# Moving one operand subtraction behind two bank additions on VectorE, at the block changes of the first stage

## The edit

At a block change the subtraction `x_lo(n + 1, T3)` moves from its place ahead of `a_c21(s)` and `ab1(s)` to the place behind them, ahead of `a_v(s + 1)`. It happens in steps 7, 15, 23 and 31. No instruction is added or taken away, and the other engines' programs are as before.

```diff
@@ -1461,10 +1461,10 @@
                     x_lo(n + 1, T1)
                 if follows:
                     a_u2(s + 1)
+                a_c21(s)
+                ab1(s)
                 if n < LAST and f == FA - 1:
                     x_lo(n + 1, T3)
-                a_c21(s)
-                ab1(s)
                 if follows:
                     a_v(s + 1)
                 if n < LAST and f == (5 if n < LAST - 1 else 1):
```

## The program it belongs to

```python
scores = q_c @ k_c.T / 8          # 8 x 8 heads, 9 chunks of 64 x 64
x  = softmax(scores) @ v_c        # -> x: 4608 tokens x 512
h  = ((x @ w1) * (x @ w2)) @ w3   # 1024 wide
x  = h @ w_out                    # 4608 x 512
h  = x @ w_in                     # 2048 wide
y  = (max(h, 0) + alpha * min(h, 0)) @ w_out2
```

## Where the time went without the edit

| | before |
|---|---|
| time, median of 3 (lowest to highest) | 1455.12 us (1454.3 to 1457.63) |
| the profiled execution: time, span | 1456.42 us, 1454.6 us |
| mean granted TensorE clock | 0.99 |
| TensorE busy | 1404.4 us, 97% |
| VectorE busy | 797.4 us, 55% |
| ScalarE busy | 432.1 us, 30% |
| GpSimd busy | 267.0 us, 18% |
| TensorE's wait for ab1 (L1419), first stage | 10.2 us in 4 waits, longest 3.1 us |

### Its profile

One profiled execution on the slowest core, in us unless ns is written; L12 is line 12 of the kernel. 1 busy time (PEld: TensorE's weight loads), 2 busy tenths in 40 slices (PEclk: granted clock), 3 DMA queues, 4 the chain that ended last, 5 costly groups with the idle time before them and its releaser, 6 DMA issues.

```text
span 1454.6 us, 21399 instructions
## 1 busy us (share of the span) xinstructions
PE 1404.4 (97%) x8592; PEld 1166.6 (80%) x8592; DVE 797.4 (55%) x1124; ACT 432.1 (30%) x711; POOL 267.0 (18%) x208
## 2 busy tenths in 40 slices
PE   7889999999999999999999999999799999999998
PEld 5668878788788888888887888888788888888887
DVE  5877765865745523444236353535396566566550
ACT  4754422423321233434323131312122222222221
POOL 2233321312312100144452111101700000000000
PEclk9999999999999999999999999999999999999999
DMA  7564755555445646454353424233653333333330
GB/s 275 190 227 187 247 175 194 190 182 189 153 160 171 238 152 204 156 179 147 116 171 134 167 109 165 105 136 138 225 160 130 130 127 98 123 128 119 131 101 29
DMA packets 96419, 231.05 MB, mean 159 GB/s; under 512 B 9920, under 2 KB 16064, under 8 KB 92608
## 3 DMA queue, kind: packets, MB, share of 16 engines
q1 hardware_dynamic: 87536, 181.45, 37.0%
q10 hardware_dynamic: 8784, 48.24, 9.4%
HBM read 144.71 MB, written 84.93 MB: 158 GB/s over the span
## 4 chain that ended last, share of the span: by engine, by line
PE 83%; DVE 4%; DMA 3%; issue 1%; POOL 1%; SPq 1%; ACT 1%; ACTq 0%; DVEq 0%; POOLq 0%
PE bank L702 27%; PE bank L706 26%; PE bank L703 26%; DMA ab_dram<-ga_w 2%; DVE xop L1282 1%; DMA g_half<-gt 1%; PE bank L745 1%; PE bank L731 1%; PE bank L720 1%; DMA yb<-y_dram 0%; DVE ga_u L1414 0%; DVE row_max L1297 0%; DVE ga_u L1419 0%; DVE row_sum L1306 0%; DVE ga_w L1404 0%
## 5 line engine op out<-in xcount | busy, mean ns | idle before, releaser
L1506 DVE TENSOR_TENSOR gt<-bank,gt 128x512 f32<-128x512 f32 (+1 forms) x200 | 124.6, 636 | 205.3 <-PE bank L706 163.4
L702 PE MATMUL bank<-wo,g_hl 128*128 128x512 f32 x576 | 224.1, 389 | 0.0
L703 PE MATMUL bank<-wo,g_hl 128*128 128x512 f32 x576 | 224.1, 389 | 0.0
L706 PE MATMUL bank<-wo,g_hl 128*128 128x512 f32 x576 | 224.1, 389 | 0.0
L702 PE MATMUL bank<-yop,wop 128*128 128x512 f32 x448 | 174.4, 389 | 1.2 <-DVE gt L1506 1.2
L706 PE MATMUL bank<-yop,wop 128*128 128x512 f32 x448 | 174.3, 389 | 0.0
L703 PE MATMUL bank<-yop,wop 128*128 128x512 f32 x448 | 174.3, 389 | 0.0
L1282 DVE TENSOR_TENSOR g_hl<-g_raw,g_hl 128x1024 fp32r<-128x1024 f32 x72 | 88.2, 1225 | 135.5 <-ACT g_hl L1224 135.5
L1224 ACT CAST g_hl<-g_raw 128x1024 fp32r<-128x1024 f32 x72 | 75.5, 1049 | 266.6 <-PE bank L706 245.4
L702 PEld LDWEIGHTS bank<-wo,g_hl 128*128 128x128 f32 x576 | 108.1, 188 | 22.6
L706 PEld LDWEIGHTS bank<-wo,g_hl 128*128 128x128 f32 x576 | 108.1, 188 | 22.5
(11 more groups left out here) (144 smaller groups left out, 2438.7 us busy)
## 6 DMA issues: line engine op xcount, KB each, us to landing
g_dram<-gt SPq DMA_DIRECT2D x128, 256.0 KB, 2.4
g_raw<-g_dram SPq DMA_DIRECT2D x64, 512.0 KB, 4.2
wab_ring<-wab_dram ACTq DMA_DIRECT2D x16, 1792.0 KB, 8.7
qk<-qkv SPq DMA_DIRECT2D x36, 512.0 KB, 5.2
ab_raw<-ab_dram SPq DMA_DIRECT2D x72, 256.0 KB, 2.8
vh<-qkv SPq DMA_DIRECT2D x36, 256.0 KB, 4.1
y_dram<-y_out ACTq DMA_DIRECT2D x9, 1024.0 KB, 4.0
yb<-y_dram SPq DMA_DIRECT2D x18, 512.0 KB, 6.0
```

The source lines that it names most:

```text
L702: nc.tensor.matmul(dst, stat(HI), mov(HI), start=first, stop=False, skip_group_check=onto)
L703: nc.tensor.matmul(dst, stat(LO), mov(HI), start=False, stop=False, skip_group_check=onto)
L706: return nc.tensor.matmul(dst, stat(HI), mov(LO), start=False, stop=last, skip_group_check=onto)
L1506: return nc.vector.tensor_tensor(tile(n, i, dst), bank[BANKS_XYZ[i % 2][k]][:, 0:width(n)], tile(n, i, src), ALU.add)
```

## Measured

The edit hardly moved the run time (-0.2%).

| | before | changed |
|---|---|---|
| time, median of 22 runs each | 1454.61 us (1451.58 to 1457.65) | 1451.55 us (1449.25 to 1455.58) |
| ratio | | 0.998, 95% interval 0.9972 to 0.9988 |
| profiled execution: time, span | 1456.42 us, 1454.6 us | 1449.80 us, 1448.0 us |
| TensorE's wait for ab1, first stage | 10.2 us in 4 | 4.5 us in 4 |
| first stage, first to last u2 (L1388) | 404.9 us | 398.1 us |

The account below looks back on a forecast made before the run. TensorE was taken as the bound, except at four block changes, where VectorE's queue held it, with ScalarE's copies binding next. Gains of 2.8, 0, 1.4 and 0.3 us sum to 4.5, giving 1450.7 us, range 1448.8 to 1453.6.

Parts of the forecast that it names:

- the rest of the stage keeps the gain: First stage, outside the block changes: TensorE is the bound there, so the summed 4.5 us is kept.
- The restart 1.65 us sooner: At a block change: c21 and ab1 go ahead of T3's subtraction, so TensorE restarts about 1.65 us sooner.
- B22 ending when it did, well ahead of its product: First change: VectorE's queue keeps its total, B22 ends at 191.1 us, ahead of 194.7 when its product began.
- ScalarE's copies as the next bound: Behind a block change: ScalarE's copies, waiting on GpSimd's T4, bind next; first attention product at about 194.8 instead of 197.57.
- The way to the other side: Full changes: stall returns in pieces, clock falls at all three, T3's subtraction slows; about 2 us lost, 1457; slower 0.04.
- GpSimd's T4 does not move: At the block changes: GpSimd's T4, on which ScalarE's queue of copies hangs, keeps its time.
- 2.8 + 0 + 1.4 us as the price of the three changes: Full block changes: attention product starts 2.8 us sooner at the first, unchanged at the second, 1.4 us at the third.
- The fourth change, estimated at 0.3 us: Last block change, with half blocks and no attention left: an estimated gain of 0.3 us.

## Afterwards

### Why the prediction was right in kind and too large in size

The prediction was 1450.7 us with a gain of 4.5 us; measured were 1451.55 us and 3.1 us (0.12% to 0.28%), and 4.0 us by the medians (0.13% to 0.38% by the ratio) in a second comparison (18 runs before, 6 changed, side by side). The way and the mechanism were right, the size was too large by the first comparison (4.5 us are 0.31%, outside its interval) and not clearly by the second, whose interval holds it. The time came nearer than the gain, by luck: it was reckoned from the median of 3 runs, 1455.12 us, and 22 runs gave 1454.61, which took 0.5 us off a miss of 1.4.

**The main cause.** The 3.07 us stall of TensorE at a block change let its clock fall in 4 of 6 cases (three changes in each of two profiles of the kernel before); the 1.43 us stall that the change leaves did so in none of 6, nor in three of a variant of the changed kernel in which ScalarE copies T4's HI half later. Where it fell, the next attention product came 1.5 us later, in one case 2.8 us; where it stayed, it came 10.44 to 10.45 us after the next step's u2 (VectorE's first bank addition for that step), and the changed kernel takes 10.45. With the old order kept and the stall filled with repeated transposes, the clock stayed up in 6 of 6 cases and the product came 10.45 to 10.46 us after u2, though ab1 was as late as before. So at the three full block changes the order as such is worth nothing, and the clock everything: 4.3 us less over the three in one pair of profiles, 3.1 in the other.

The Trainium skill ("TensorE: Matmul & The Clock Gate", section "HAM oscillation — how this bites in real kernels") describes this loss, waits between groups of matmuls after which the engine runs at half clock, and says in "What's actually happening" that the hardware's watch isn't tied to the kernel's start. By that the same stall may cost the clock in one execution and not in the next, and the traces agree: the same 3.07 us, 4 of 6.

**The sum of falls in the whole.** Mean granted clock and time go together: over the 22 runs of the changed kernel the fitted line has 1.3 us less per 0.001 of clock (with much scatter: correlation -0.66). In the second comparison before stood at 0.9903 (18 runs), changed at 0.9940 (6 runs) beside it: 3.7 x 1.3 = 4.8 us, where the means differ by 4.6 us. This is a correlation, which fits; the shown part is that at the block changes. It has a counterexample: the old order with the stall filled had a higher clock than before (0.9922 and 0.9919) and wasn't faster (1455.31 and 1456.30 us against 1455.25 and 1455.67), while its third stage took 354.5 and 355.5 us instead of 347.8 to 350.8. The changed kernel with the same filling, which it doesn't need, took 1454.08 us against 1455.67, less than half of the gain it has without: so the filling has a price of its own elsewhere. So that the whole kernel's 3.1 us are these clock falls is argued from the profiles, and no run shows it by itself. That the rest of the stage keeps the gain was right: six steps between two changes take 70.62 or 70.63 us in either kernel.

**The restart 1.65 us sooner, and B22 ending when it did, well ahead of its product.** The first two were right: the stall went from 3.06 to 1.43 us, and B22's LO half ended 6.83 us after u2, before 6.82, since VectorE's queue was only reordered. The third was wrong: it compared B22's end with the moment at which the product began in an execution whose clock had fallen (194.7 us, 10.4 us after u2). With the restart sooner and the clock up the product was ready first, and TensorE waited 0.83 us for B22. It cost nothing only because ScalarE's copies ended later still.

**ScalarE's copies as the next bound.** Right: expected at 10.5 us after u2, measured 10.45. With T4's HI half moved behind those copies in the changed kernel the wait of 0.5 us vanished at all three changes, the attention product came 9.85 to 9.87 us after u2 and the kernel took 1448.0 us; B22's 0.83 us stayed.

**The way to the other side.** It had the stall come back in pieces before the products of T3, B22 and the attention, and the clock fall at all three changes. The pieces came, 0.83 us before B22's and 0.5 us before the attention product (T3's had none), but the clock stayed up: 1.00 at all three. T3's subtraction took 1.55 us instead of 1.72 and B22's 2.80 instead of 2.62, so VectorE lost nothing to GpSimd in sum.

**GpSimd's T4 does not move.** Right in its end: 5.75 us after u2 in both. Its parts shifted: the product before it took 1.27 instead of 2.25 us, T4 itself 3.37 instead of 2.37, while VectorE's subtractions overlapped other instructions of it. The subtraction took 1.22 us beside an idle GpSimd and up to 2.8 us beside a busy one. The Trainium skill ("SBUF — State Buffer", section "SBUF: two separate sides") has GpSimd and those VectorE instructions with two SBUF inputs take turns at one pair of ports, which one instruction holds to its end; the longer subtraction and the unchanged sum fit that, but no run here varied it by itself.

**The term that was mis-sized: 2.8 + 0 + 1.4 us as the price of the three changes.** The profiled pair gave just that, 2.83 + 0 + 1.46. But these are the falls of one execution, and the prediction took them for the price of every one, nothing at the second change and 2.8 at the first. In the second profile of the kernel before the first change cost nothing and the others 1.5 each, 3.1 us in all. Whether 4.3 us is too much for a typical execution two profiles can't say. The clock speaks against that: the first profile had 0.990, like the mean of 39 other executions of the kernel before (0.9903 and 0.9902), the second 0.994, more than any of them (0.987 to 0.993). So why 3.1 to 4.0 us were measured and not 4.5 stays open in part.

**The fourth change, estimated at 0.3 us.** T3's subtraction had taken 1.45 us there beside GpSimd, ahead of ab1; with it gone TensorE's wait for ab1 went from 1.04 to 0.24 us, and the next u2 came 0.7 us sooner. But the step after waits for c12, whose addition waits for a store, and two steps on 0.15 us were left in this pair of profiles (12.82 and 12.67 us) and 1.1 us in the second pair (13.14 and 12.06). The estimate is neither confirmed nor refuted.

### What to carry to other kernels

A stall of about 3 us of a busy TensorE can cost its own length and then half the clock for some microseconds; before pricing its removal, look whether the clock fell with it, and in more than one profile, since the same stall did so in 4 of 6 cases here. Follow the next waits too: with the clock up, a stall shortened by 1.64 us gave nothing here, since ScalarE's queue stood behind them. A filler that holds the clock may cost elsewhere what it saves: here it kept the clock up at the stalls and the whole was no faster.

### What was not expected of the hardware

- The same stall (3.06 to 3.08 us, same instructions around it) let the clock fall in 4 of 6 cases. The loss was 1.5 us in three of them and 2.8 us in one, by how long the clock stayed down: over the 10 us from u2 on its mean was 0.83 in the three and 0.66 in the one.
- Sixteen small transposes in the stall, which left TensorE 1.04 us idle ahead of the product that waits for ab1, kept the clock at 1.00 in 6 of 6 cases.
- The filled kernels' third stage was 352.8 to 355.5 us long instead of 347.8 to 350.8, with an identical program there; 1.8 to 5 us of it are matmuls at a lower clock. The cause is open.
